# Attention and two MoE layers: plain fp32 matmuls for the memory retrieval and the first 256 queries, and five weight tiles split later

## The edit

The memory retrieval takes `mem32` and `qp` (fp32, not split), and the values of the first query group take `v32` and `pt0` (fp32), with one matmul in place of three. The low parts of the query features, of the memory and of that group's probabilities are no longer made. `v32` has two buffers now, filled straight from DRAM. The splits of weight tiles 3 to 7 of the first layer move out of the attention into the first chunk of that layer. On TensorE:

```diff
@@ memory, values
-                products(ps_o[:, 0:c1 - c0], (mem_h[:, half, 0, :], mem_l[:, half, 0, :]),
-                         [x[:, half, c0:c1] for x in (qph, qpl)], True, False)
+                pe.matmul(ps_o[:, 0:c1 - c0], mem32[:, half, :], qp[:, half, c0:c1], start=True, stop=False)
...
-                if j < NT:
+                if g == 0:
+                    for h in range(2):
+                        last = pe.matmul(ps_o[:, 0:n], v32[:, half, j, h:h + 2, :].rearrange("p a d -> p (a d)"),
+                                         pt0[:, h, j, 0:n], start=False, stop=j == 1 and h == 1)
+                elif j < NT:
```

On ScalarE and GpSimd, the weight tiles (`W_EARLY = 3`, `LAG = 2`, `FT = 8`):

```diff
@@ ScalarE
+            def split_w1(tile):
+                act.wait_ge(ld_w1, 16 * tile + 16)
+                copy(w1h[:, tile, :, :], raw1[:, :, tile * P:(tile + 1) * P]).then_inc(w1_hi, 1)
...
-                    elif what == "weights":
-
-                        act.wait_ge(ld_w1, 16 * pair + 16)
-                        copy(w1h[:, bass.ds(pair, 1), :, :].rearrange("p o k c -> p (o k) c"),
-                             raw1[:, :, bass.ds(pair * P, P)]).then_inc(w1_hi, 1)
+                    elif what == "weights" and pair < W_EARLY:
+                        split_w1(pair)
@@ ScalarE, chunk
                         soft_hi(n + 1, s + 1)
                     if not (last and s + LAG >= FT):
                         soft_exp_ln(n + LAG, s + LAG)
+                    if c == 0 and s + W_EARLY < FT:
+                        split_w1(s + W_EARLY)
                     if c == 0 and s + LAG < FT:
                         split_w2(s + LAG)
@@ GpSimd
+            def split_w1(tile):
+                pool.wait_ge(w1_hi, tile + 1)
+                pool.tensor_tensor(w1l[:, tile, :, :], raw1[:, :, tile * P:(tile + 1) * P],
+                                   w1h[:, tile, :, :].bitcast(F32), ALU.subtract).then_inc(w1_lo, 1)
...
+            for tile in range(W_EARLY, FT):
+                split_w1(tile)
             pool.wait_ge(o_lo, G * NP + G)
             pool.wait_ge(w1_lo, FT)
```

On VectorE the steps `("parts", 0)`, `("parts", 1)`, `("item", 3)` and `("item", 4)` go:

```diff
-                elif item == 3:
-                    last = less(qpl[:, half, 0:NT * P], bank[:, :], qph[:, half, 0:NT * P])
-                elif item == 4:
-                    last = less(qpl[:, half, NT * P:S], bank[:, 0:TAIL], qph[:, half, NT * P:S])
```

More of the change, by code:

```diff
@@ L46 @@
 DVE_STEPS = [
-    ("max", 2), ("parts", -1), ("item", 0), ("sum", 1), ("max", 3), ("phi", 1), ("parts", 0), ("sum", 2),
-    ("item", 1), ("max", 4), ("phi", 3), ("parts", 1), ("sum", 3), ("item", 2), ("max", 5), ("x", -1), ("parts", 2),
-    ("parts", 3), ("keep", 0), ("sum", 4), ("item", 3), ("parts", 4), ("parts", 5), ("max", 6), ("item", 4),
+    ("max", 2), ("parts", -1), ("item", 0), ("sum", 1), ("max", 3), ("phi", 1), ("sum", 2),
+    ("item", 1), ("max", 4), ("phi", 3), ("sum", 3), ("item", 2), ("max", 5), ("x", -1), ("parts", 2),
+    ("parts", 3), ("keep", 0), ("sum", 4), ("parts", 4), ("parts", 5), ("max", 6),
     ("x", 0), ("sum", 5), ("parts", 6),
@@ L53 @@
     ("half", 0), ("gate", 0), ("half", 1), ("phi0", 1), ("max", 0), ("first", 0), ("max", 1), ("first", 1),
-    ("phi0", 3), ("max", 2), ("first", 2), ("keep0", 0), ("sum", 0), ("max", 3), ("sum", 1), ("first", 3),
-    ("max", 4), ("first", 4), ("sum", 2), ("phi", 1), ("parts", 0), ("item", 0), ("parts", 1), ("parts", 2),
+    ("phi0", 3), ("max", 2), ("first", 2), ("keep0", 0), ("sum", 0), ("max", 3), ("sum", 1),
+    ("max", 4), ("sum", 2), ("phi", 1), ("item", 0), ("parts", 2),
     ("sum", 3), ("keep", 0), ("item", 1), ("phi", 3), ("parts", 3), ("item", 2), ("sum", 4), ("parts", 4),
-    ("max", 5), ("parts", 5), ("item", 3), ("max", 6), ("x", 0), ("item", 4), ("sum", 5), ("parts", 6),
+    ("max", 5), ("parts", 5), ("max", 6), ("x", 0), ("sum", 5), ("parts", 6),
 ]
@@ L93, in build @@
     SK = 8
+    W_EARLY = 3
     SK_AT = [(1, "T1"), (2, "T0"), (3, "T1"), (4, "T0"), (4, "T3"), (5, "T1"), (6, "T0"), (7, "T0")]
@@ L151, in build @@
         k_nat, o = at_("k_nat", o, [P, NJ, P])
-        v_nat, o = at_("v_nat", o, [P, NT, P])
+        z_nat, o = at_("z_nat", o, [P, 2, P])
+        v32, o = at_("v32", o, [P, 2, NT, 3, D])
         vh, o = at_("vh", o, [P, 2, NT, 3, D], F32R)
         vl, o = at_("vl", o, [P, 2, NT, 3, D], F32R)
[L156 to L159, removed]
+        mem32, o = at_("mem32", o, [P, 2, P])
+        vt_nat, o = at_("vt_nat", o, [P, P])
+        vth, o = at_("vth", o, [P, 2, P], F32R)
+        vtl, o = at_("vtl", o, [P, 2, P], F32R)
         phi_e, o = at_("phi_e", o, [P, NJ, P])
@@ L167, in build @@
         kl, o = at_("kl", o, [P, 2, S], F32R)
-        qph, o = at_("qph", o, [P, 2, S], F32R)
-        qpl, o = at_("qpl", o, [P, 2, S], F32R)
+        qp, o = at_("qp", o, [P, 2, S])
         mask, _ = at_("mask", o, [P, P])
         prob, o = at_("prob", o, [P, POFF[8] + NJ * P])
[L172 to L178, removed]
+        pt0, o = at_("pt0", o, [P, 2, GKEYS[0], GCOLS[0][1] - GCOLS[0][0]])
+        pth1, o = at_("pth1", o, [P, 2, GKEYS[1], GCOLS[1][1] - GCOLS[1][0]], F32R)
+        ptl1, o = at_("ptl1", o, [P, 2, GKEYS[1], GCOLS[1][1] - GCOLS[1][0]], F32R)
         beta_all, o = at_("beta_all", o, [P, H])
@@ L195, in build @@
         h_work, o = at_("h_work", X1, [P, 4, N1])
-        assert 4 * N1 <= 2 * NJ * P + NT * P
+        assert 4 * N1 <= 2 * NJ * P + 2 * P
         W20 = o
@@ L487, in part_places @@
             if b == 0:
-                return to[0][:, :, 0, 0:P], bank[:, 0:2 * P].rearrange("p (h c) -> p h c", h=2)
+                return pt0[:, :, 0, 0:P], bank[:, 0:2 * P].rearrange("p (h c) -> p h c", h=2)
             if b == 1:
-                return (to[0][:, :, 0:2, P:2 * P],
+                return (pt0[:, :, 0:2, P:2 * P],
                         bank[:, 0:4 * P].rearrange("p (h j c) -> p h j c", h=2, j=2))
@@ L493, in part_places @@
                 c = P * (STEP[blocks[0]] - 2)
-                return to[1][:, blocks[0] % 2, 0:nj, c:c + P], bank[:, 0:nj * P].rearrange("p (j c) -> p j c", c=P)
+                return to[:, blocks[0] % 2, 0:nj, c:c + P], bank[:, 0:nj * P].rearrange("p (j c) -> p j c", c=P)
             if b == 6:
-                return (to[1][:, :, 0:4, 2 * P:2 * P + QB].rearrange("p h j c -> p j h c"),
+                return (to[:, :, 0:4, 2 * P:2 * P + QB].rearrange("p h j c -> p j h c"),
                         bank[:, :].rearrange("p (j h c) -> p j h c", j=4, h=2))
             rows = slice(h * QB, (h + 1) * QB)
-            return to[1][rows, 0, 4, 2 * P:2 * P + QB], bank[0:TAIL, rows]
+            return to[rows, 0, 4, 2 * P:2 * P + QB], bank[0:TAIL, rows]
         PART_DONE = [1, 1, 2, 2, 3, 4, 5, 6, 8]
@@ L515, in load_heads @@
             def load_heads(dst, src, pair, done):
-                pair = place_of(pair)
+                half, pair = pair % 2, place_of(pair)
                 both = src[bass.ds(2 * pair, 2), :, :]
                 for h in range(2):
-                    sp.dma_start(dst[:, 0:NT, h * D:(h + 1) * D],
-                                 src[bass.ds(2 * pair + h, 1), 0:NT * P, :].rearrange("o (j p) d -> p (o j) d", p=P))                        .then_inc(done, 16)
-                if dst is v_nat:
+                    to = v32[:, half, :, 2 * h, :] if dst is v32 else dst[:, 0:NT, h * D:(h + 1) * D]
+                    sp.dma_start(to, src[bass.ds(2 * pair + h, 1), 0:NT * P, :].rearrange("o (j p) d -> p (o j) d", p=P))\
+                        .then_inc(done, 16)
+                if dst is v32:
                     for h in range(2):
-                        sp.dma_start(mem_nat[h * QB:(h + 1) * QB, 1, h * D:(h + 1) * D],
+                        sp.dma_start(vt_nat[h * QB:(h + 1) * QB, h * D:(h + 1) * D],
                                      both[h:h + 1, NT * P:S, :].rearrange("o p d -> p (o d)")).then_inc(done, 16)
@@ L555, in load_pair @@
                     sp.wait_ge(nat_zeroed, 1)
-                load_heads(v_nat, v3, pair, ld_v)
+                if pair > 1:
+                    sp.wait_ge(o_ready, G * pair + 2)
+                load_heads(v32, v3, pair, ld_v)
                 for h in range(2):
-                    sp.dma_start(mem_nat[h * D:(h + 1) * D, 0, h * D:(h + 1) * D],
+                    sp.dma_start(mem32[h * D:(h + 1) * D, pair % 2, h * D:(h + 1) * D],
                                  m3[bass.ds(2 * place_of(pair) + h, 1), :, :].rearrange("o p d -> p (o d)")).then_inc(ld_m, 16)
@@ L619, in _ @@
             pool.wait_ge(pool_seq, 1)
-            pool.memset(mem_nat[:, :, :], 0.0).then_inc(nat_zeroed, 1)
+            pool.memset(mem32[:, :, :], 0.0)
+            pool.memset(vt_nat[:, :], 0.0).then_inc(nat_zeroed, 1)
             pool.memset(ident[:, :], 0.0).then_inc(pool_seq, 1)
@@ L640, in _ @@
             pool.memset(ones[:, :], 1.0).then_inc(consts, 1)
+            pool.memset(v32[:, :, :, 1, :], 0.0)
             for x in (vh, vl):
@@ L667, in split_v @@
                     pool.wait_ge(ld_v, 64 * pair + 64)
```

(73 more changed lines are left out.)

## What the kernel has to compute

```python
# attention: B, H, S, D = 2, 8, 576, 64
scores = scale * q @ k^T, causal; a = softmax(scores); local = a @ v
q_p = phi(q)                                 # elu(q) + 1
mem_out = (q_p @ M_prev) / (q_p . z_prev + 1e-6)
x = g * mem_out + (1 - g) * local            # g = sigmoid(beta), per head
# -> x: 1152 tokens x 512
x = softplus(x @ w_in) @ w_out               # w_in 512 x 2048: the first layer
# then a gate with 8 Sinkhorn iterations, and 8 experts: out += P[:, e] * (relu(x @ w1[e]) @ w2[e])
```

## Where the time went without the edit

| | |
|---|---|
| time, median of 3 (lowest to highest) | 1104.39 us (1104.32 to 1105.17) |
| the profiled execution, its span | 1101.4 us |
| TensorE busy | 1088.4 us, 99% of the span |
| VectorE busy | 802.6 us, 73% |
| GpSimd busy | 515.1 us, 47% |
| ScalarE busy | 496.2 us, 45% |
| attention loop, 55 to 80 us: TensorE, VectorE, ScalarE, GpSimd busy | 25.00, 24.31, 22.26, 23.04 of 25 us |
| attention loop, 80 to 105 us: the same | 25.00, 23.85, 21.91, 23.16 of 25 us |
| start, 0 to 30 us: TensorE, VectorE busy | 22.64, 22.81 of 30 us |
| first layer, 205 to 230 us: TensorE, ScalarE, GpSimd busy | 25.00, 15.56, 5.71 of 25 us |

### One profiled run, no edit

The page is one execution under the profiler, slowest core; times in us unless marked ns, Lnnn a source line. Parts: engine busy times, 40 slices in busy tenths (PEclk is TensorE's granted clock), DMA queues, the critical chain, the costliest instruction groups (busy, mean ns, idle before and its releaser), DMA issues.

```text
span 1101.4 us, 19943 instructions
## 1 busy us (share of the span) xinstructions
PE 1088.4 (99%) x6752; PEld 991.2 (90%) x6752; DVE 802.6 (73%) x1402; ACT 496.2 (45%) x1127; POOL 515.1 (47%) x546
## 2 busy tenths in 40 slices
PE   7999999999999999999999999999999999999999
PEld 5888999999997899899899898999999998998997
DVE  7999775557778888776767768667676677767664
ACT  5998765667775233433333333233233232333331
POOL 7899682215358425343443525425343353424420
PEclk9999999999999999999999999999999999999999
DMA  5443001011111110210201101110111101102002
GB/s 123 102 109 91 21 1 59 1 65 51 40 39 40 39 58 20 58 58 21 76 19 57 45 32 57 38 57 19 57 57 38 57 19 57 57 19 62 16 2 86
DMA packets 67706, 52.94 MB, mean 48 GB/s; under 512 B 32576, under 2 KB 56384, under 8 KB 67648
## 3 DMA queue, kind: packets, MB, share of 16 engines
q1 hardware_dynamic: 66448, 51.93, 15.7%
q10 hardware_dynamic: 1200, 0.27, 0.1%
HBM read 49.83 MB, written 2.36 MB: 47 GB/s over the span
## 4 chain that ended last, share of the span: by engine, by line
PE 93%; DVE 2%; issue 1%; ACT 1%; POOL 1%; SPq 1%; DMA 0%; POOLq 0%; ACTq 0%; DVEq 0%
PE ps_y L1838 39%; PE ps_h L1838 29%; PE ps_g L1838 14%; PE ps_o L1838 4%; PE ps_p L1883 2%; PE ps_s L1857 2%; PE ps_s L1838 1%; PE ps_y L2124 0%; DVE zl L1275 0%; ACT h_work L1080 0%; PE ps_t L1810 0%; PE ps_t L1822 0%; DVE h L1510 0%; ACT h_work L1078 0%; DMA raw<-in_moe_w_in_dram 0%
## 5 line engine op out<-in xcount | busy, mean ns | idle before, releaser
L771 POOL TENSOR_TENSOR h<-u,p 128x256 f32<-128x256 f32 (+1 forms) x72 | 64.2, 892 | 439.5 <-DVE u L1476 439.5
L1499 DVE SCALAR_TENSOR_TENSOR zl<-h,zh 128x256 fp32r<-128x256 f32 (+1 forms) x256 | 203.7, 813 | 6.6 <-ACT zh L1063 6.6
L1838 PE MATMUL ps_y<-w2c_h,zh 128*128 128x512 f32 x512 | 199.8, 390 | 0.0
L1838 PE MATMUL ps_y<-w2c_l,zh 128*128 128x512 f32 x512 | 199.2, 389 | 0.0
L1838 PE MATMUL ps_y<-w2c_h,zl 128*128 128x512 f32 x512 | 198.9, 388 | 0.0
L1063 ACT ACTIVATE zh<-h 128x256 fp32r<-128x256 f32 (+1 forms) x256 | 106.9, 441 | 134.0 <-POOL h L771 58.9
L865 ACT ACTIVATE s<-ps_h 128x256 f32<-128x256 f32 (+1 forms) x72 | 29.4, 408 | 291.0 <-PE ps_h L1838 291.0
L764 POOL TENSOR_TENSOR w1c_l<-ws,w1c_h 128x1024 fp32r<-128x1024 f32 x36 | 104.8, 2912 | 53.2 <-ACT w1c_h L865 53.2
L1838 PEld LDWEIGHTS ps_y<-w2c_h,zl 128*128 128x128 f32 x512 | 96.1, 188 | 20.1
L1838 PEld LDWEIGHTS ps_y<-w2c_h,zh 128*128 128x128 f32 x512 | 96.2, 188 | 19.0
L1838 PEld LDWEIGHTS ps_y<-w2c_l,zh 128*128 128x128 f32 x512 | 96.2, 188 | 18.4
(11 more groups left out here) (330 smaller groups left out, 3042.3 us busy)
## 6 DMA issues: line engine op xcount, KB each, us to landing
rc<-in_moe_w_dram SPq DMA_DIRECT2D x64, 512.0 KB, 3.6
q_nat<-in_q_dram SPq DMA_DIRECT2D x16, 128.0 KB, 2.5
v_nat<-in_v_dram SPq DMA_DIRECT2D x16, 128.0 KB, 2.4
raw<-in_moe_w_in_dram SPq DMA_DIRECT2D x8, 256.0 KB, 3.3
raw<-in_moe_w_out_dram SPq DMA_DIRECT2D x8, 256.0 KB, 3.5
rc<-in_moe_w_in_dram SPq DMA_DIRECT2D x4, 512.0 KB, 5.6
rc<-in_moe_w_out_dram SPq DMA_DIRECT2D x4, 512.0 KB, 4.2
out_dram<-acc SPq DMA_DIRECT2D x8, 256.0 KB, 2.0
```

The source lines that it names most:

```text
L771: pool.tensor_tensor(h22[:, 0:n], u3[:, 0:n], p5[:, 0:n], ALU.add).then_inc(h22_done, 1)
L1499: dve.scalar_tensor_tensor(out=z_place(u, quarter, 1), in0=rows[:, 0:n], scalar=0.0, in1=z_place(u, quarter, 0).bitcast(F32), op0=ALU.max, ...
L1838: last = pe.matmul(dst, a[x], b[y], start=start and i == 0, stop=stop and i == 2)
```

## A guess before measuring

TensorE was taken to bound the kernel where the change acts; 3.6 us of longer matmuls plus 8.3 us of idle waits less 1.5 us given back made +10.4 us, so 1114.5 us, range 1108.0 to 1118.5 us.

## Timing with the edit

Slower: a run takes 3.4% more time than it did.

The kernel after takes 1143.08 us (median of 4, 1141.92 to 1143.65) against 1104.78 us before: ratio 1.0343, 95% interval 1.0329 to 1.0358, slower by 38.3 us. The forecast was 1114.5 us.

A forecast was written before the change was run, and what follows sets the result against it.

The forecast's parts named there:

- 3.6 us for longer matmuls: Attention, TensorE: 6 fp32 matmuls for 18 fp32r ones cost 0.45 us more per pair, 3.6 us over eight.
- 8.3 us of waits for the weight tiles that are split late: First layer: TensorE idles 1.55 us for each of four late-split tiles and about 2.1 for the first, 8.3 us.
- 1.5 us that the start and the last pair should give back: First 30 us and last pair: some TensorE waits go as VectorE loses four subtractions a pair, about 1.5 us.
- The other side, VectorE as the pace: Attention loop: VectorE paces, so saved subtractions take off 12 us over seven pairs, about 1100.5 us; chance of faster 0.05.

## Afterwards

### Why the prediction was wrong

The direction was right and the size was not: 10 us forecast, 38.3 measured. The forecast was a sum of three terms: 3.6 us for longer matmuls, 8.3 us of waits for the weight tiles that are split late, less 1.5 us that the start and the last pair should give back.

**The main cause was not in the sum.** The change makes the transfer of the values wait until all of the pair before the last is done, since TensorE now reads the transfer's buffer itself. All loads go through one queue in order, so the keys and queries of the next pair stand behind that wait. The failed step is that the sum had no term for this: in it TensorE is never without its queries in the attention, although the new wait of the DMA queue, `if pair > 1: sp.wait_ge(...)`, stands in the change. The wait for the queries cost TensorE 19.0 us in five waits, and behind each the granted clock fell to 0.50, which is 1.2 GHz. Without it (a third buffer, nothing else changed) the kernel took 1117.0 us in place of 1143.1: 26.1 of the 38.3 us. With the third buffer for the small memory matrix alone, and the wait only for the first query group, the last reader of the values' buffer, it took 1116.9 us. Put alone into the kernel before, the line made it 30.9 us slower. With the wait kept but two weight loads taken from behind it, the kernel took 1131.2 us: it is what queues behind the wait that is late. The trace of the kernel before could have told it. There the same loads take 5.8 us (values to z, 90.69 to 96.47) and 3.5 us (keys and queries, 98.63 to 102.10) to issue, the queries 2.1 to 2.6 us to land, and the values of the older pair end 7.9 us after the q transposes (105.41 to 113.30 in its chain of waits). That gives an estimate of 19.3 to 19.8 us for a pair, where it was 14.9 us; measured were 20.5 to 21.2. The Trainium skill says in DMA: Bandwidth & Descriptors, Issuing engines are not separate DMA queues, that the sequencer's time to start a transfer is "usually small relative to the DMA itself". For one transfer the trace agrees (0.43 to 0.74 us to issue, about 3 us to land for the last). But the fifteen behind the wait are issued one after another, and that takes 8.7 us.

**The late splits: the mechanism and the idle time were right, the price 1.4 to 2.7 us short.** After each hidden product ScalarE's softplus and high part and GpSimd's low part come one after another, 3.6 us, and TensorE has 2.08 us of other work meanwhile. Forecast were five waits of 2.1 and 1.55 us, 8.3 us in sum; the trace has 2.13, 1.43 and three of 1.57, which is 8.3. Alone in the kernel before they made it 9.7 us slower, and taking them out of the kernel after gave 11.0 us. The rest is, in the kernel after, a stretch at clock 0.50 after the first wait (one step took 7.4 us in place of 6.0) and some 0.25 us a step beyond wait and work. The cost is the distance and not the place: with each tile split two steps ahead in place of one, four of eight tiles still late, all of it vanished (1106.5 us against 1117.0).

**The fp32 matmuls: right for a pair; the 1.5 us that were to come back did not.** Forecast were 0.45 us a pair, from two passes at 1.68 ns a column. With the wait and the late splits both gone the pair took 15.30 us against 14.92, 0.38 us more; the four value matmuls took 0.43 us each, as computed. The kernel as a whole was 0.9 us slower, interval from 0.1 us faster to 2.1 slower, against the 2.1 us that 3.6 less 1.5 come to. That 0.9 is lower still does not bear out the 1.5: the traces do not show it at either end. At the q transposes near 31 us the two are level (30.70 us against 30.77), so the start hid about the 0.4 us of one pair, and that is no more than the start varies (31.27 in the run with the third buffer alone). At the first hidden product, behind the last pair, the fp32 kernel is 2.5 us late (134.58 against 132.09). The medians of the spans differ by 2.25 us too (1104.15 against 1101.9). The device time differs by less, since it exceeds the span by 2.0 us in this kernel and by 3.5 us in the kernel before on that chip; why is open. The Trainium skill gives in FP8 and Floating Point Precision, TensorE Precision Notes, four passes for true fp32. The trace agrees in time: 0.43 us for 256 columns is 4 cycles of 2.4 GHz a column, though it shows two records and not four. Three fp32r matmuls of 256 columns took 0.36 us (twelve took 1.44), so here splitting into three is the cheaper form on TensorE.

**The other side, VectorE as the pace: ruled out.** Then the saved subtractions would have taken 12 us off. VectorE's busy share from 30 to 130 us fell from 93% to 82% with the fp32 form alone, and the pair became no shorter. TensorE set the pace at 99.5% before.

**The parts add up.** The wait 26.1 us, the late splits 11.0 and the fp32 form 0.9 are 38.0 of the 38.3 us.

### What to carry to other kernels

When an operand is no longer copied before its last use, its buffer is held longer; look up who refills it, what that queue carries behind the refill, and whether those loads still come in time. Wait for the last reader of the buffer and not for the end of the whole step: with the awaited count one lower, and a third buffer for the small memory matrix, 26 us came back. Work that is moved into a tight loop needs a distance from its use that is longer than its chain: one step of 4.16 us more, against a chain of 3.6 us, took away all of the 11 us.

### What the runs showed of the hardware

- An idle stretch costs twice where TensorE's clock falls behind it. Behind each of five waits of 3.5 to 4.3 us the clock stood at 0.50 for about 2 us or more. With two weight loads taken from behind the queue's wait the waits were 2.2 to 2.5 us; the clock stayed at 1.00 behind four of them, that of 2.50 us too, and fell to 0.50 behind one of 2.47 us; the kernel gained 11.9 us from 1.2 us less of issue a pair. One 2.1 us wait in the first layer was also followed by a stretch at 0.50, so the length of the wait alone does not decide it.
- With nothing to wait for, the DMA queue took 0.43 to 0.74 us for each issue, with no clear tie to the size (16 to 256 KB).
- The device time exceeds the span by 1.8 to 2.0 us in all kernels with the fp32 matmuls and by 2.5 to 3.5 us in all without them (medians of each). No run shows why.
